# Reordering the mixing stage: rests of u, token halves, weight rests and x moves

**Profiler page.** The page is one execution under the profiler, slowest core; times in us unless marked ns, Lnnn a source line. Parts: engine busy times, 40 slices in busy tenths (PEclk is TensorE's granted clock), DMA queues, the critical chain, the costliest instruction groups (busy, mean ns, idle before and its releaser), DMA issues.

```text
span 863.1 us, 28313 instructions
## 1 busy us (share of the span) xinstructions
PE 794.3 (92%) x12144; PEld 731.4 (85%) x12144; DVE 586.6 (68%) x1092; ACT 448.3 (52%) x856; POOL 330.1 (38%) x388
## 2 busy tenths in 40 slices
PE   1588999999999998899999999999898999999998
PEld 1477878878778787689999999999898999999997
DVE  5678999999999998658346256257376845756644
ACT  6758888888888786355233242243334323223221
POOL 8868788898787853041000000000012121221220
PEclk9979999999999999899999999999999999999999
DMA  8113211111211101110000000001632222221311
GB/s 298 55 54 115 56 57 52 56 51 54 60 44 56 35 22 58 77 57 1 1 1 1 0 0 0 1 11 55 206 97 46 72 57 47 82 52 30 101 29 55
DMA packets 63524, 47.49 MB, mean 55 GB/s; under 512 B 40624, under 2 KB 57520, under 8 KB 63408
## 3 DMA queue, kind: packets, MB, share of 16 engines
q1 hardware_dynamic: 63408, 45.79, 17.9%
HBM read 36.27 MB, written 9.44 MB: 53 GB/s over the span
## 4 chain that ended last, share of the span: by engine, by line
PE 53%; DVE 25%; ACT 9%; issue 8%; DMA 2%; POOL 2%; SPq 1%; DVEq 0%; ACTq 0%; POOLq 0%
PE dense_ps L1114 15%; PE dense_ps L1116 15%; PE dense_ps L1115 15%; DVE w_more L697 6%; DVE t L701 5%; DVE state_pair L742 3%; ACT t L481 2%; DVE g_pair L1582 1%; DVE state L733 1%; DVE ul_pair L726 1%; DVE yf L746 1%; ACT ul_pair L481 1%; PE extra_ps L916 1%; ACT n_high L481 1%; PE z_ps L895 1%
## 5 line engine op out<-in xcount | busy, mean ns | idle before, releaser
L1332 POOL TENSOR_TENSOR vn_f<-vn_f 128x384 f32<-128x384 f32 x24 | 24.4, 1016 | 391.5 <-DMA vn_f<-x_rows 220.1
L1114 PE MATMUL dense_ps<-w_spatial_pair,vn_pair 128*128 128x384 f32 x336 | 112.5, 335 | 1.4 <-DVE vn_pair L1570 1.4
L1115 PE MATMUL dense_ps<-w_spatial_pair,vn_pair 128*128 128x384 f32 x336 | 112.3, 334 | 0.0
L1116 PE MATMUL dense_ps<-w_spatial_pair,vn_pair 128*128 128x384 f32 x336 | 112.2, 334 | 0.0
L697 DVE TENSOR_TENSOR w_more<-t_ps,ident_band_lower 64x256 f16<-64x256 f32 x192 | 80.0, 417 | 3.4 <-PE t_ps L877 0.9
L701 DVE STREAM_TRANSPOSE t<-z 128x512 f16<-128x512 f16 x96 | 65.0, 694 | 4.5 <-ACT z L481 4.4
L1371 ACT ACTIVATE vn_f<-vn_f,quarter 128x384 f32<-128x384 f32 x24 | 14.8, 617 | 101.5 <-DVE vn_f L1564 101.5
L1114 PEld LDWEIGHTS dense_ps<-w_spatial_pair,vn_pair 128*128 128x128 f32 x336 | 63.1, 188 | 2.2 <-issue 2.2
L1115 PEld LDWEIGHTS dense_ps<-w_spatial_pair,vn_pair 128*128 128x128 f32 x336 | 63.1, 188 | 0.0
L1116 PEld LDWEIGHTS dense_ps<-w_spatial_pair,vn_pair 128*128 128x128 f32 x336 | 63.1, 188 | 0.0
L1570 DVE TENSOR_TENSOR vn_pair<-vn_f,vn_pair 128x384 fp32r<-128x384 f32 x48 | 30.1, 633 | 46.1 <-ACT vn_pair L1339 46.1
(11 more groups left out here) (222 smaller groups left out, 2519.6 us busy)
## 6 DMA issues: line engine op xcount, KB each, us to landing
qT_in<-in_q SPq DMA_DIRECT2D x24, 256.0 KB, 2.6
k_in<-in_k SPq DMA_DIRECT2D x24, 192.0 KB, 2.3
v_in<-in_v SPq DMA_DIRECT2D x24, 192.0 KB, 2.5
x_rows<-vn_f SPq DMA_DIRECT2D x96, 48.0 KB, 2.1
vn_f<-x_rows SPq DMA_DIRECT2D x24, 192.0 KB, 2.3
outT<-g_f SPq DMA_DIRECT2D x6, 576.0 KB, 3.0
w_spatial_f<-in_w_spT SPq DMA_DIRECT2D x3, 768.0 KB, 6.1
w_in_f<-in_k SPq DMA_DIRECT2D x3, 576.0 KB, 7.5
```

Source lines behind the costliest of these rows:

```text
L1114: mm(out, lhs(LO), rhs(HI), start=first, stop=False)
L1115: mm(out, lhs(HI), rhs(LO), start=False, stop=False)
L1116: return mm(out, lhs(HI), rhs(HI), start=False, stop=last)
```

**Starting point.**

| what | before |
|---|---|
| median of three runs | 862.91 us |
| the profiled execution's own time | 864.81 us |
| its span in the trace | 863.1 us |
| TensorE busy (matmul), share of the span | 794.3 us, 92% |
| TensorE weight loads busy | 731.4 us, 85% |
| VectorE busy | 586.6 us, 68% |
| ScalarE busy | 448.3 us, 52% |
| GpSimd busy | 330.1 us, 38% |
| mean granted TensorE clock | 0.986 of full speed |

**Computes.**

```python
def _moe2_ref(x, w_theta, w_tok_r, w_tok_i, w_ch) -> np.ndarray:
    theta = x @ w_theta
    cos_t, sin_t = (np.cos(theta), np.sin(theta))
    zr = x * cos_t
    zi = x * sin_t
    yr = np.einsum('ts,bsd->btd', w_tok_r, zr)
    yi = np.einsum('ts,bsd->btd', w_tok_i, zi)
    y = yr + yi
    u = x + y
    return (u + np.maximum(u @ w_ch, 0.0)).astype(np.float32)
```

**Modification.** In VectorE's list the rests of u for the second token half move in front of the next batch's `turn` and `x_block`; the next batch's first `z_split` moves behind the first three channel outputs; `wtok_rests` moves behind `turn` and `x_block`; and ahead of the loop `z_split(0, 0)` and `x_block(2)` change places. In TensorE's list the sixth token block is done half by half (first both products of the first 384 tokens, then both of the second), `theta(0, 0)` moves ahead of all MLP outputs of the last batch, and the wait for the last MLP output moves behind `theta(0, 1)`. ScalarE takes the first sines one output copy earlier, and the first highs between two output copies. SyncE makes the first two x moves ahead of two weight loads. No operation is added or taken away.

```diff
--- before.py
+++ after.py
@@ -1287,11 +1287,11 @@
             sp.wait_ge(sp_prod, PRIME + B * 8)
             for s in (1, 2, 3):
                 token_rows(s)
+            x_move(0)
+            x_move(1)
             sp.wait_ge(g_rest, PRIME + B * 8)
             token_rows(5)
             sp.dma_start(wch_raw[:, LO], rows(wch_dram, 0, KX)).then_inc(ch_in, 16)
-            x_move(0)
-            x_move(1)
             sp.wait_ge(o_prod, PRIME + B * 6)
             token_rows(4)
             x_move(2)
@@ -1425,8 +1425,10 @@
                     if last and i == 5:
                         wtok_highs(0)
                 for i, (j, h) in enumerate(outs):
-                    if last and i == KX + 1:
+                    if last and i == KX:
                         turn_waves(0, 0)
+                    if last and i == KX + 2:
+                        turn_highs(0, 0)
                     settle(act, quarter_made, 1)
                     act.wait_ge(o_prod, PRIME + b * 6 + i + 1)
                     copy(xT[:, j, bass.ds(b * S + h * HALF, HALF)], ps[:, bk.bank(O0 + i), 0:HALF]).then_inc(o_out, 1)
@@ -1453,7 +1455,6 @@
             with act.Fori(1, B - 1) as b:
                 mlp(b, False, False)
             mlp(B - 1, False, True)
-            turn_highs(0, 0)
             mix(0, True, False)
             with act.Fori(1, B - 1) as b:
                 mix(b, False, False)
@@ -1584,10 +1585,10 @@
 
             def mix(b, first, last):
                 for s in range(1, NS):
+                    turn(b, s)
+                    x_block(b * NS + s + 2)
                     if first:
                         wtok_rests(s)
-                    turn(b, s)
-                    x_block(b * NS + s + 2)
                     z_split(b, s)
                 if first:
                     wch_rests()
@@ -1601,14 +1602,14 @@
                 u_rests(b, 0, 2)
                 for d in range(KX):
                     u_add(b, 1, d)
+                for d in range(KX):
+                    u_rests(b, 1, d)
                 if not last:
                     turn(b + 1, 0)
                     x_block((b + 1) * NS + 2)
-                for d in range(KX):
-                    u_rests(b, 1, d)
-                if not last:
-                    z_split(b + 1, 0)
                 for i, (h, j) in enumerate(tiles):
+                    if not last and i == KX:
+                        z_split(b + 1, 0)
                     dve.wait_ge(c_prod, PRIME + b * 6 + i + 1)
                     dve.wait_ge(stored[h], PRIME + b * 16)
                     stt(out=ob[:, h, j], in0=psy(j, h), scalar=0.0, in1=xcol(b, h, j), op0=ALU.max, op1=ALU.add)\
@@ -1621,8 +1622,8 @@
             x_block(0)
             x_block(1)
             turn(0, 0)
+            z_split(0, 0)
             x_block(2)
-            z_split(0, 0)
             dve.wait_ge(o_out, PRIME + B * 6)
             for b in range(B):
                 mix(b, b == 0, b == B - 1)
@@ -1709,8 +1710,7 @@
                 if first:
                     pe.wait_ge(wout_rest, 1)
                 for i, (j, h) in enumerate(outs):
-                    if last_batch and i == KX:
-                        pe.wait_ge(g_bias, PRIME + B * 8)
+                    if last_batch and i == 0:
                         pe.wait_ge(th_rest, 1)
                         theta(0, 0)
                     free(b, O0 + i)
@@ -1726,20 +1726,27 @@
                 t, r = b * NS + s, s % 2
                 if s == 0:
                     pe.wait_ge(c_out, PRIME + b * 6)
-                for n in (0, 1):
-                    pe.wait_ge(z_rest, PRIME + 2 * t + n + 1)
-                    for h, d in tiles:
+                parts = [(n, tiles) for n in (0, 1)] if s < NS - 1 else \
+                    [(n, [hd for hd in tiles if hd[0] == h]) for h in (0, 1) for n in (0, 1)]
+                for i, (n, part) in enumerate(parts):
+                    if i < 2:
+                        pe.wait_ge(z_rest, PRIME + 2 * t + n + 1)
+                    for h, d in part:
                         last = three(mm, psy(d, h), lambda a: zs[:, a, r, n, d * P:d * P + P],
                                      lambda a: wtok(a, s, n, h * HALF, HALF),
                                      s == 0 and n == 0, s == NS - 1 and n == 1)
-                        if s == NS - 1 and n == 1 and h == 0 and d == KX - 1:
-                            last.then_inc(y_half, 1)
+                    if s == NS - 1 and i == 1:
+                        last.then_inc(y_half, 1)
                 last.then_inc(z_used, 1)
 
             def mix(b, first, last_batch):
                 for s in range(NS):
                     if s < NS - 1:
+                        if first and s == 0:
+                            pe.wait_ge(g_bias, PRIME + B * 8)
                         theta(b, s + 1)
+                    if first and s == 0:
+                        pe.wait_ge(o_out, PRIME + B * 6)
                     if first:
                         pe.wait_ge(wtok_rest, s + 1)
                     tokens(b, s)
@@ -1760,7 +1767,6 @@
             with pe.Fori(1, B - 1) as b:
                 mlp(b, False, False)
             mlp(B - 1, False, True)
-            pe.wait_ge(o_out, PRIME + B * 6)
             mix(0, True, False)
             with pe.Fori(1, B - 1) as b:
                 mix(b, False, False)
```

**Effect.** New time over old: 0.9833, so faster.

The kernel after takes 848.68 us (median of four runs, 848.23 to 849.81) against 862.92 us; the ratio is 0.9833 with an interval of 0.9806 to 0.9860, so it is faster by 1.7%, or 14.2 us between the medians. The profiled execution has a span of 847.0 us against 863.1.

A forecast was written before the change was run, and what follows sets the result against it. TensorE was taken to bound the mixing stage. From 862.9 us, about 6 us at the borders and 7.5 us in the first batch (9.5 less about 2 kept) gave 849.4 us, 846 to 855 us 8 times in 10.

The forecast's parts named there:

- What bounds: Mixing stage: TensorE bounds it, most 4 us slices hold 24 to 25 weight loads; only slices where it starves come back.
- The borders between batches: Borders between batches: rests of u's second half put first, three borders about 1.6 us each; about 6 us with the last.
- The half-by-half sixth block: Last border, where no angles cover the wait: first half of u ready earlier, an estimated 1 us.
- The start of the first batch: First mixing batch: TensorE waits about 2.5 us for first tokens, as x's trip to DRAM queues behind weights.
- The steps of the first batch: First batch: about 0.8 us in each of four steps, token highs and rests before angles; 2.3 us before last block.
- The reserve: First batch: about 2 us kept off 9.5 us for a shorter start wait and rests slowed beside GpSimd.
- The clock: First batch, after the wait before the last block: a clock of 0.62 costs about 1.5 us.

**Why the prediction was right.**

The forecast was 849.4 us, 846 to 855; measured 848.68 us, against 862.92 before. The main cause is that TensorE, which bounds the mixing stage, stopped waiting for operands: its waits in front of weight loads from 600 us on fell from 16.9 to 1.6 us. The stage, counted from the first x transpose to the end of the span, became 16.1 us shorter in the profiled executions (254.65 to 238.55 us). No matmul was taken away. Below, missing loads are the time of a stretch in which no weight load runs.

- **What bounds.** The forecast said that TensorE bounds the stage and that only starved slices can be won back. The trace agrees: after the change nearly every slice of 4 us from 600 us to the end holds 24 to 25 weight loads.
- **The borders between batches.** Forecast 6 us from four borders; 7.7 us of missing loads (2.0, 2.15, 2.15 and 1.3) came back. That the rests of u, put first, no longer fall beside GpSimd's products was right: three of them took 3.02 us before and 1.49 after. The step that failed inside this term is that this move by itself would give 1.6 us at each of three borders. With it alone the kernel took 861.25 us (863.13 before in the same set), and only about 0.7 us came back at each; 1.4 to 1.5 us were still missing, because the next batch's z rests stood in front of all six outputs, and the next tokens wait for the outputs. With the z rests moved behind three outputs as well the kernel took 856.15 us (861.66 before in that set), and only 0.1 us was missing at the three borders. So two moves carry this term, and the forecast's working named one.
- **The half-by-half sixth block.** Forecast 1 us, at the last border only. With that order undone in the kernel after, the stage was 1.45 us longer and 1.3 us of waits on the rests of u came back at the last border alone. It also has a second use that the forecast did not see: with the z rests put back in front of the outputs, and the rests of u left in their new place, the half order kept two of the three borders full, and only the first lost 1.33 us.
- **The start of the first batch.** The forecast blamed x's trip to DRAM behind the weight loads. With the first two x moves put back, 3.2 us more of loads went missing before the first tokens and the kernel took 851.26 us, so the late trip was the cause; the first tokens start at 621.5 us where they started at 624.6. The term was read too small: the forecast's 2.5 us are those of one slice, while the wait for the first tokens was 2.99 us, and a wait of 0.96 us for the MLP's output copies just ahead of it stood at nothing.
- **The steps of the first batch.** Forecast 0.8 us from each of four steps and part of the 2.3 us before the sixth block, by putting the token weights' rests behind the angles. That move alone brought the kernel to 858.53 us (863.13 before in the same set) and took 4.6 of 9.2 us of missing loads out of the first batch.
- **The reserve.** The forecast kept 2 us for a shorter wait at the start and for token rests slowed beside GpSimd; 1.65 us of loads are still missing, so the size was nearly right. The reason for the second half was the wrong way round: VectorE's token rest takes 1.72 us where it took 1.76, and it is GpSimd's product that stretches, from 1.01 to about 2.28 us in four of the five blocks. The chain to the sixth block, where 0.84 us are left, runs through that product.
- **The clock.** Before, the granted clock had a mean of 0.62 in the 4 us behind the wait for the sixth block, so part of them ran at 1.2 GHz; 16 loads went through where a full slice has 24 to 25. The forecast put this at 1.5 us, and the profiled execution after shows no fall in the stage. It is the least certain term: with only the rests of u moved, or these and the z rests, the clock fell at the start of the first batch (0.69 and 0.57 in the slice from 624 us) and not behind the wait for the sixth block, though neither move touches that batch's six blocks.
- **The sum.** In the profiled executions the borders gave back 7.7 us and the first batch 9.0 (7.5 of loads, 1.5 of clock), where the forecast had 6 and 7.5; both terms were about 1.5 us too small. The medians differ by 14.2 us where the two stages differ by 16.1. That the forecast came within 0.7 us of the median is therefore in part luck; that it came within its range is less so, since most of the waits that went are those it named.

The parts account for the whole. The missing loads that they gave back one by one, 4.6 us for the token weights' rests, 3.1 for the start, 6.2 for the rests of u with the z rests and 1.3 for the half order at the last border, come to 15.2 us, as many as the whole change (16.8 us missing before, 1.65 after).

What stays open: whether the rests of u need their new place once both the half order and the z rests' place are there, and whether the x moves by themselves would give the whole gain at the start; neither was tried. The start's 3.1 us by itself rest on one trace, since with the start alone the kernel took 860.79 us, not to be told from the 863.13 before.

**What to carry to other kernels.**

Where one engine bounds a stage, list the slices in which it is short of work and ask of each which operand came last; a reordering of the side engines can win back that sum, and here a clock that fell behind one of the waits (about 1.5 us). On an engine that works its list in order, an operation that must wait for three other engines should not stand ahead of results that are ready and that the bottleneck needs next: moving one producer forward only brought out the next one behind it, so follow the list on until the bottleneck's next input. Compare the length of the changed stage, from a common event in both traces, when whole times of one kernel are scattered by half a per cent.

**What the runs showed of the hardware.**

VectorE and GpSimd hold each other up by whole operations. In the kernel after, VectorE's order of time:

```profile
624.58 1.72 DVE L1480 TENSOR_TENSOR w_spatial_pair<-w_spatial_f,w_spatial_pair 128x1536 fp32r<-128x1536 f32 x1
```

and GpSimd's in the same kernel:

```profile
624.89 2.27 POOL L1332 TENSOR_TENSOR vn_f<-vn_f 128x384 f32<-128x384 f32 x1 [4.39 <-ACT vn_f L1371]
627.13 1.01 POOL L1334 TENSOR_TENSOR vn_f<-vn_f 128x384 f32<-128x384 f32 x1
```

GpSimd's product was issued 0.31 us into VectorE's operation and ended 0.86 us after that operation did (627.16 against 626.30); its twin, with VectorE free, takes 1.01 us, so all but some 0.15 us of its work came behind VectorE's end. VectorE's operation lost nothing. In the kernel before it was the other way round too: of three rests of u the first, begun before GpSimd's first product, took 0.52 us, and the two beside the products 1.36 us each, together 3.02 us in place of 1.49. The Trainium skill, in "SBUF — State Buffer", section "SBUF: two separate sides", says that the shared port pair is an exclusive lock, held for the whole instruction by whichever of the two starts first, and that a VectorE operation with two inputs in SBUF takes part in it against a GpSimd operation that reads SBUF. The trace agrees, with 2.27 against 1.01 us; and the profile books the blocked time as busy time of the loser, not as a wait.

VectorE's three outputs at the second border of the kernel after (728.13 us, 1.45 us) take one of their operands from PSUM. GpSimd's product beside them was not held up:

```profile
728.45 1.02 POOL L1332 TENSOR_TENSOR vn_f<-vn_f 128x384 f32<-128x384 f32 x1 [13.56 <-ACT vn_f L1371]
```

The granted clock does not follow the length of a wait in a fixed way. At the start of the first batch the weight loads waited once for 0.96 us and then again, in four kernels with the same start. The clock fell behind a second wait of 2.42 us (to 0.69 in the slice from 624 us, with only the rests of u moved) and of 2.67 us (to 0.57, with the z rests moved too), so partly at 1.2 GHz; it stayed at 1.00 behind one of 2.75 us (with only the token weights' rests moved) and of 2.99 us (in the kernel before).
